# A two-layer feed-forward kernel: in the second layer a gate is rounded and split behind the next unit's activation, with a third gate tile

## The diff under test

Four edits, all for second-layer units.

- `after_next(u)` is true for a second-layer unit whose predecessor is of the second layer too, but for the last unit of all (123 of the 256 periods). In these periods ACT takes the exponential of unit u first and then rounds unit u - 1, and DVE takes elu 1 and elu 2 of unit u first and then splits unit u - 1. Other periods keep their order.
- `gate(u)` gives the gate's tile: in the second layer the units of a group take g[:, 0], g[:, 1] and `spare` in turn. `spare` is 1024 columns of the staging room, behind `res`.
- `last_in_gate(u)` is the unit that last used the tile: three units back from a group's third unit on. The exponential waits for its split.
- The first use of `spare` also waits until the weights' splits out of the staging room are done (s_wim, s_wir, s_wol).

```
+        spare = stg[:, :, :].rearrange("p q n -> p (q n)")[:, STG:STG + 2 * TOK]
...
+        def gate(u):
+            if layer(u // NPAIR):
+                return [g[:, 0, :], g[:, 1, :], spare][(urank(u) - 1) % (GROUP * NPAIR) % NG]
+            return g[:, u % 2, :]
+
+        def last_in_gate(u):
+            return u - NG if layer(u // NPAIR) and (urank(u) - 1) % (GROUP * NPAIR) >= 2 else u - 2
+
+        def after_next(u):
+            return 0 < u < NUNIT - 1 and layer(u // NPAIR) == 1 and layer((u - 1) // NPAIR) == 1
...
@@ scalar
-                if 0 < u <= NUNIT and layer((u - 1) // NPAIR):
+                if 0 < u <= NUNIT and layer((u - 1) // NPAIR) and not after_next(u):
                     gate_hi(u - 1)
...
                     if u >= 2:
-                        eng.wait_ge(s_glo, u - 1)
+                        eng.wait_ge(s_glo, last_in_gate(u) + 1)
+                    if layer(u // NPAIR) and urank(u) == NG:
+                        eng.wait_ge(s_wim, NPIECE)
+                        eng.wait_ge(s_wir, 2 * NPIECE)
+                        eng.wait_ge(s_wol, lows_before(NPIECE))
...
-                        eng.activation(g[:, u % 2, :], hidden(u), fn).then_inc(s_fn, 1)
+                        eng.activation(gate(u), hidden(u), fn).then_inc(s_fn, 1)
...
+                    if after_next(u):
+                        gate_hi(u - 1)
...
@@ vector
-                if 0 < u <= NUNIT and layer((u - 1) // NPAIR):
+                if 0 < u <= NUNIT and layer((u - 1) // NPAIR) and not after_next(u):
                     gate_low(u - 1)
                 if u < NUNIT:
                     if layer(u // NPAIR):
                         elu(u)
+                        if after_next(u):
+                            gate_low(u - 1)
```

More of the change, by code:

```diff
@@ L395, in gate_hi @@
                     eng.wait_ge(s_mm2, u - NG + 1)
-                eng.activation(ghi[:, u % NG, :], g[:, u % 2, :], ACT.Copy).then_inc(s_ghi2, 1)
+                eng.activation(ghi[:, u % NG, :], gate(u), ACT.Copy).then_inc(s_ghi2, 1)
             eng.dma_start(xa[:, 0, :], x_rows[0, :, 0, 0:HALO + TOK]).then_inc(s_xa[0], 16)
@@ L589, in gate_low @@
                     eng.wait_ge(s_mm2, u - NG + 1)
-                eng.tensor_tensor(glo[:, u % NG, :], g[:, u % 2, :], ghi[:, u % NG, :].bitcast(F32),
+                eng.tensor_tensor(glo[:, u % NG, :], gate(u), ghi[:, u % NG, :].bitcast(F32),
                                   ALU.subtract).then_inc(s_glo, 1)
             def elu(u):
-                e = g[:, u % 2, :]
+                e = gate(u)
                 eng.wait_ge(s_fn, u + 1)
```

## Where the time went without the edit

| | |
|---|---|
| median of 3 runs | 1077.64 us |
| profiled execution | 1077.81 us |
| its span, first to last instruction | 1076.1 us |
| PE busy / weight loads (PEld) busy | 99% / 88% |
| DVE busy | 72% |
| ACT busy | 59% |
| granted clock of PE | full in nearly all of the span |

### One profiled run, no edit

The page is one execution under the profiler, slowest core; times in us unless marked ns, Lnnn a source line. Parts: engine busy times, 40 slices in busy tenths (PEclk is TensorE's granted clock), DMA queues, the critical chain, the costliest instruction groups (busy, mean ns, idle before and its releaser), DMA issues.

```text
span 1076.1 us, 22916 instructions
## 1 busy us (share of the span) xinstructions
PE 1068.9 (99%) x9728; PEld 948.4 (88%) x9728; DVE 772.0 (72%) x937; ACT 631.5 (59%) x751; POOL 10.6 (1%) x15
## 2 busy tenths in 40 slices
PE   9999999999999999999999999999999999999997
PEld 8999999988888888888888888888888888888886
DVE  7866578888856537888876553888887764478876
ACT  8767765455566665544565656554556665554454
POOL 1200000000000000000000000000000000000000
PEclk9999999999999999999999999999999999999999
DMA  6410100001000000000110000000011000000000
GB/s 198 98 33 16 53 1 4 13 16 31 16 16 16 16 1 2 13 4 16 31 31 1 16 16 1 1 16 12 7 29 31 2 1 2 1 2 16 16 2 29
DMA packets 19571, 22.28 MB, mean 21 GB/s; under 512 B 3088, under 2 KB 14352, under 8 KB 19472
## 3 DMA queue, kind: packets, MB, share of 16 engines
q1 hardware_dynamic: 16912, 19.50, 6.3%
q0 software_dynamic: 2176, 0.79, 0.7%
q10 hardware_dynamic: 384, 0.53, 0.2%
HBM read 14.52 MB, written 6.29 MB: 19 GB/s over the span
## 4 chain that ended last, share of the span: by engine, by line
PE 86%; DVE 10%; ACT 4%; issue 1%
PE acc L770 44%; PE hid L750 40%; DVE glo L590 4%; DVE g L598 4%; ACT ghi L396 3%; DVE g L596 2%; PE acc L899 1%; PE acc L906 0%; DVE mixb L489 0%; PE acc L880 0%; DVE mixa L489 0%; PE acc L750 0%; DVE wi L528 0%; DVE wi L521 0%; ACT stg L388 0%
## 5 line engine op out<-in xcount | busy, mean ns | idle before, releaser
L750 PE MATMUL hid<-x,wi 64*128 64x512 f32 x4335 | 666.0, 378 | 0.6 <-ACT x1d L355 0.6
L750 PEld LDWEIGHTS hid<-x,wi 64*128 64x128 f32 x4335 | 506.0, 186 | 46.8 <-ACT x1d L355 1.0
L770 PE MATMUL acc<-ghi,wo 64*128 64x512 f32 x3036 | 517.9, 376 | 0.0
L590 DVE TENSOR_TENSOR glo<-g,ghi 128x1024 fp32r<-128x1024 f32 x255 | 312.4, 1225 | 279.0 <-ACT g L440 138.4
L770 PE MATMUL acc<-glo,wo 64*128 64x512 f32 x2024 | 417.1, 380 | 0.0
L770 PEld LDWEIGHTS acc<-ghi,wo 64*128 64x128 f32 x3036 | 385.4, 186 | 31.8
L770 PEld LDWEIGHTS acc<-glo,wo 64*128 64x128 f32 x2024 | 281.2, 186 | 35.8 <-DVE g L598 13.9
L396 ACT ACTIVATE ghi<-g 128x1024 fp32r<-128x1024 f32 x128 | 135.3, 1057 | 257.2 <-DVE g L598 255.0
L440 ACT ACTIVATE g<-hid 128x1024 f32<-128x1024 f32 x254 | 257.5, 1014 | 2.9 <-PE hid L750 2.6
L432 ACT ACTIVATE ghi<-hid 128x1024 fp32r<-128x1024 f32 x125 | 128.0, 1024 | 170.0 <-PE hid L750 169.8
L598 DVE SCALAR_TENSOR_TENSOR g<-hid,g 128x1024 f32<-128x1024 f32 x128 | 156.8, 1225 | 4.4
(11 more groups left out here) (79 smaller groups left out, 260.7 us busy)
## 6 DMA issues: line engine op xcount, KB each, us to landing
stg<-w_in SPq DMA_DIRECT2D x16, 256.0 KB, 3.3
outT<-stg SPq DMA_DIRECT2D x16, 256.0 KB, 2.0
xa<-x_rows SPq DMA_DIRECT2D x15, 259.0 KB, 3.0
stg<-w_out SPq DMA_DIRECT2D x16, 192.0 KB, 3.6
xb<-x_rows SPq DMA_DIRECT2D x30, 65.5 KB, 2.7
outT<-tail SPq DMA_DIRECT2D x15, 128.0 KB, 2.3
wo<-w_out POOLq DMA_DIRECT2D x4, 128.0 KB, 3.8
xa<-x_rows ACTq DMA_DIRECT2D x1, 259.0 KB, 3.1
```

The source lines that it names most:

```text
L590: eng.tensor_tensor(glo[:, u % NG, :], g[:, u % 2, :], ghi[:, u % NG, :].bitcast(F32), ALU.subtract).then_inc(s_glo, 1)
L750: return eng.matmul(hidden_part(u, t), wt, in_turn(mv), start=t == home and n == 0, stop=t == home and n == 4 if u < LAG else t != home an ...
L770: return eng.matmul(acc[s % 2][:, bank, :], wt[rows, 2 * j + t, cols], in_turn(mv), start=leads and j == 0 and n == 0, stop=not leads and ...
```

## Timing with the edit

Run time went down by 0.89%.

The changed kernel takes 1068.12 us (median of 4 runs, 1067.94 to 1068.49); before it was 1077.65 us (4 runs on the same chip). The ratio is 0.9911, 95% interval [0.9899, 0.9923]: 9.5 us faster, where 9.8 was forecast. The profiled execution's span went from 1076.1 to 1066.8 us.

What follows compares the result with a forecast made beforehand. Second-layer periods were taken as bound by a 4.21 us ring through ACT's and DVE's queues, above PE's 4.10 floor. Gains of 8.0 + 1.8 = 9.8 us took 1077.64 to 1067.8 us, range 1067.1 to 1071.5.

Steps and rivals of the forecast that it cites:

- The loss in the second layers: From period 35 to 255, 220 periods take 910.23 us against a PE floor of 902.2: 8.0 us lost.
- the ring: Second layer: rounding, split, next unit's elu 1, elu 2, next rounding through ACT's and DVE's in-order queues; 4.21 us, PE floor 4.10.
- Step 1: Reordering both queues cuts the ring; the exponential then waits for PE alone, and the rounding never decides.
- Step 2: PE's load waiting for the moved split comes 0.09 us late per second-layer period; cost 0, at most 5.5 us.
- 0.11 given back: Weight loads on PE: the first 0.11 us of a load's lateness is regained at once and costs nothing.
- Step 3: DVE's extras (longest 1.07 us, 1.09 free) and ACT's swaps and roundings do not push the next unit: 0.
- Step 4: Without the third tile the exponential waits for a split at 409.80, wanted at 409.75; with it, cost 0.
- Steps 5 and 6: Second layers reach PE's floor, gaining 8.0 us; the chain after the last period's start ends 1.8 us nearer.
- The split that starts only at elu 2's end: Rival on DVE: no overlap, load 0.21 us late, 6 us lost, 1073.8 us; late split (1068.9 to 1074.5) 20%.
- Contention: Rival: ACT's rounding beside the elu steps stretches both by 15%, costing 16 us: 1084 us; chance 3%.
- my signs: Groups about 131.2 us, no L770 waits on elu 2, load waits near 0.1 us on the split, end 1.8 us nearer.

Runs made afterwards that it cites:

- the variant without waits for elu 2: Changed kernel with the split of unit u-1 between elu 1 and elu 2 of unit u, except unit 254's split, kept behind elu 2: 1068.04 us.
- The delays of known length: Changed kernel with a DVE operation ahead of each of the 123 moved splits: 1070.87 us with 128x16, 1087.19 us with 128x512.

## Afterwards

### Why the prediction was right

**What bounded the kernel: right.** The loss in the second layers came back whole, and the waits of the ring went with it. The tile alone left all of it in place, DVE's order with the tile removed all of it.

**Step 1, order on both queues: right in the sum, too wide in the cause.** I gave the gain to both queues. The runs show that DVE's order with the tile suffices (1068.01 us), and that ACT's order without DVE's makes the kernel 25 us slower, since the split then holds the elu steps until a rounding that comes a whole exponential later.

**Step 2, the new wait: cost 0 as taken, but the lateness was not as worked out.** I had the load 0.09 us late and 0.11 given back. In the trace it is 0.26 late. What I had left out is that PE's two row halves don't have to run side by side. In the changed kernel the upper half lags. Its fifth load stands at 412.44, 1.05 us into the period, where a free period has the fifth pair at 0.86; the lower half's sixth stands at 412.47, 1.08 into it, on time. It reads in the exponential too, which follows the upper half's last matmul: 0.60 and not 0.42 into the period, 0.18 later. Measured by its own half the load is 0.26 - 0.19 = 0.07 us late, near the forecast's 0.09, and since the exponential and with it the split move with that half, the lag does not feed on itself. A lag of this size costs nothing in a period.

The lag is no work of the change. The kernel before has it too, in the period that starts at 148.62 (its upper half's fifth load is the one at 149.67):

```profile
148.62 0.62 PEld L770 LDWEIGHTS acc<-ghi,wo 64*128 64x128 f32 x5
149.24 0.19 PEld L770 LDWEIGHTS acc<-glo,wo 64*128 64x128 f32 x1
...
149.67 0.19 PEld L750 LDWEIGHTS hid<-x,wi 64*128 64x128 f32 x1
```

There it ends between 198 and 210 us, where the loads begin to wait for elu 2, and the periods of the earlier trace rows, from which I worked out the times, come after that. The changed kernel has no such waits and keeps the lag to its end. What begins it, and why the variant without waits for elu 2 loses it too, no run shows.

The delays of known length then fit the size: 0.03 us was spare, where the forecast had 0.11 - 0.09 = 0.02 and the traces give 0.11 - 0.07 = 0.04, and beyond it half is paid. As for the 0.11 us that is given back: in the earlier trace rows the next load starts 0.11 us after the late one, half of the usual spacing of 0.22. The Trainium skill, page "TensorE: Matmul & The Clock Gate", section "LDWEIGHTS (loading the stationary operand)", gives the time of a load in ns as about its columns over 1.2, by which 128 columns take an estimated 107 ns. The spacing of 0.11 us agrees with that; the recorded duration of a load, 0.18 to 0.19 us, is longer.

**Step 3, what queues behind: right.** Neither extras nor swaps pushed a unit; even with 0.33 us more on DVE in each period the time followed the line of the split's lateness.

**Step 4, the third tile: right that it is needed, far too small in what it is worth.** I compared two times, 409.80 against 409.75, which makes it 0.05 us short, and put no time on the way from the split's end to the exponential's start. In the kernel with two tiles that took another 0.08 us, and a wait in a ring is paid in each turn: the period is 4.23 us, 0.13 above the floor, and 123 of them make the 16 us by which that kernel is slower than the one with the tile.

**Steps 5 and 6, the floor and the end: the sum was 0.2 us too large.** The end came 1.6 us nearer, not 1.8, and the missing 0.2 is the lag of the upper half: a period is timed from the lower half's first load, and the last exponential starts as much later behind it. The variant in which the halves run side by side by then has its last split's load 10.04 us after the last period's start, as worked out, but that period starts 0.18 later, so nothing is gained or lost by the lag. The flaw is in the sum. In the kernel before the lower half was ahead by 0.2 us at period 35 and no longer at period 255, so that 0.2 of its 8.0 us was this lead and not PE's loss; timed on the upper half the 220 periods gain 7.8 us and the end 1.8. The forecast took the 8.0 of one half and the 1.8 of the other, 9.8, where 9.6 was to be had.

**The rivals.** The split that starts only at elu 2's end: it overlaps by 0.09 (414.91 against 413.77 + 1.23). (Of the two rules that the prediction takes from the page "VectorE: DVE Perf Modes" of the Trainium skill, the section "Two Vector instructions with no wait between them" describes this trace, "The DRAIN you can't avoid" taken alone does not.) Had it not overlapped, the split would have started 0.12 us later, which by the line of the delays is an estimated (0.12 - 0.03) / 2 x 123 = 5.5 us. Contention: elu 1 went from a median of 686 ns to 694, elu 2 stayed at 1225, in 128 cases each. The 0.008 us, where 0.18 was needed to turn the sign, are no sign of contention either: in the trace before the four cases of elu 1 that follow a wait took 693 to 696 ns with ACT idle beside them, and those right behind another operation 684 to 691, whether ACT worked or not; after the change 127 of the 128 follow a wait. Of my signs one failed: I expected listed waits of the weight loads for the split in most periods. The profile of the changed kernel lists none, although the load is late in each period: the queue stood idle before it for only 0.07 us (from 411.39 + 0.62 = 412.01 to 412.08), since a load of the other half ran in between. The load's start is the sign that works for such small delays; in the kernels with longer ones the waits are listed.

### What to carry to other kernels

Where a period of the slow layer is longer than the busiest engine's own work, write out the ring over all in-order queues with start-to-start times; an engine that is 72% busy can be the bound through its order alone. When an order cuts one ring, look for the ring that its buffers close, and take the parts apart: here ACT's order added nothing, the tile alone brought nothing, and the order without the tile made the kernel slower. A wait that comes once per period and reaches two periods ahead is paid at half its length, and one in a ring of one period in full; a kernel at the floor can still stand 0.03 us from the edge, so an order with more to spare is worth having even if its time is the same.

### What the runs showed of the hardware that I had not expected

- Two halves of the array's rows, fed by one queue, ran about 0.2 us apart (fifth load of the upper half at 1.05 us of a period and not 0.86) for whole stretches at 4.10 us for a period, the same as side by side.
- The handoff from the split to an exponential that waits for it took 0.08 us from end to start (444.26 + 1.22 to 445.56; the median of 118 is 0.09) where other handoffs between DVE and ACT took 0.03 (median of 128 in the kernel before, elu 2 to rounding). The exponential has two waits there (s_glo, s_hid), and the one for the split is an instruction of its own ahead of it. The Trainium skill, page "Perfetto Trace Analysis", section "Identifying Dependency Chains", says that such instructions may be inserted for further waits; it gives no price. Whether that is the cause was not tried.
- A DVE operation of 128x16 is recorded with 0.16 us but moves the next one by only 0.07.
